# Retention in a fused three-stage kernel: the order of the state update and of the output of the step ahead of it

### What does this kernel compute?

```python
# q, k, v: (4 batches, 8 heads, 576 positions, 64)
scores = scale * np.matmul(q, k.transpose(0, 1, 3, 2))
gamma = 1.0 - 2.0 ** (-5.0 - np.arange(H, dtype=np.float32))
rel = pos[:, None] - pos[None, :]
Dmat = np.where(rel >= 0, gamma[:, None, None] ** rel[None, :, :], 0.0)
attn = np.matmul(scores * Dmat, v)
# then, on 2304 tokens of 512 features:
x = _moe_ref(attn_as_tokens, w_in, w_out, g_ln)   # 512 -> 1024 -> 512
return _moe2_ref(x, w_in2, w_out2)                # 512 -> 2048 -> 512
```

### Which lines change?

In each step the output of the step ahead is now issued before the step's update, on TensorE; ScalarE's copy of that output is issued before its copy of the state. No operation is added or taken away.

```diff
@@ ScalarE
             for b in range(BATCH):
                 for t in range(NT):
+                    if (b, t) != (0, 0):
+                        keep_x(*divmod(step(b, t) - 1, NT))
                     if t < UPDATES:
                         keep_state(b, t)
-                    if (b, t) != (0, 0):
-                        keep_x(*divmod(step(b, t) - 1, NT))
                     if (b, t) in WIN_HI_AT:
                         hi_win(WIN_HI_AT.index((b, t)))
             keep_x(BATCH - 1, NT - 1)
@@ TensorE
             for b in range(BATCH):
                 for t in range(NT):
                     scores(b, t)
+                    if (b, t) != (0, 0):
+                        retention_out(*divmod(step(b, t) - 1, NT))
                     if t < UPDATES:
                         updates(b, t)
-                    if (b, t) != (0, 0):
-                        retention_out(*divmod(step(b, t) - 1, NT))
             retention_out(BATCH - 1, NT - 1)
```

### What does the profiler show before the change?

One profiled execution on the slowest core, in us unless ns is written; L12 is line 12 of the kernel. 1 busy time (PEld: TensorE's weight loads), 2 busy tenths in 40 slices (PEclk: granted clock), 3 DMA queues, 4 the chain that ended last, 5 costly groups with the idle time before them and its releaser, 6 DMA issues.

```text
span 682.8 us, 10636 instructions
## 1 busy us (share of the span) xinstructions
PE 656.5 (96%) x4086; PEld 572.7 (84%) x4086; DVE 447.7 (66%) x689; ACT 269.2 (39%) x502; POOL 285.8 (42%) x221
## 2 busy tenths in 40 slices
PE   7998999999999999969999999999999999999996
PEld 4877887887887887969989998888889999988885
DVE  5665786084183264036999777799997777777774
ACT  1352566265264156133434333343334333333330
POOL 3376156756557037222444332344444422223331
PEclk9999999999999999998999999999999999999999
DMA  8995404674764406040445554554444558544412
GB/s 329 403 408 215 125 0 167 259 267 172 267 256 170 169 10 268 0 170 7 195 174 210 209 210 185 194 238 170 169 170 175 202 185 325 212 182 170 169 62 92
DMA packets 30865, 129.03 MB, mean 189 GB/s; under 512 B 2784, under 2 KB 12000, under 8 KB 22624
## 3 DMA queue, kind: packets, MB, share of 16 engines
q1 hardware_dynamic: 30384, 128.01, 48.4%
q10 hardware_dynamic: 432, 0.36, 0.2%
HBM read 100.57 MB, written 27.79 MB: 188 GB/s over the span
## 4 chain that ended last, share of the span: by engine, by line
PE 78%; ACT 8%; DVE 7%; issue 3%; DMA 1%; POOL 1%; SPq 0%; DVEq 0%; ACTq 0%; POOLq 0%
PE psum L1099 27%; PE psum L1081 24%; PE psum L1025 13%; PE psum L994 6%; PE psum L968 3%; PE psum L932 3%; DVE solu L779 2%; ACT junk L602 2%; ACT solu L596 2%; ACT lnT L613 2%; PE psum L946 2%; PE psum L962 1%; DMA qk<-qk 1%; DVE acc L880 1%; DVE gate L866 1%
## 5 line engine op out<-in xcount | busy, mean ns | idle before, releaser
L514 POOL TENSOR_TENSOR gs<-gate,gs 128x384 fp32r<-128x384 f32 x96 | 117.6, 1226 | 250.2 <-ACT gs L683 250.2
L1099 PE MATMUL psum<-o_ring,gs 128*128 128x512 f32 x864 | 202.4, 392 | 2.3 <-issue 2.3
L1099 PEld LDWEIGHTS psum<-o_ring,gs 128*128 128x128 f32 x864 | 162.9, 189 | 35.9 <-issue 2.7
L1081 PE MATMUL psum<-toks,w_ring 128*128 128x384 f32 x1008 | 182.4, 338 | 8.0 <-ACT kept L660 5.6
L1081 PEld LDWEIGHTS psum<-toks,w_ring 128*128 128x128 f32 x1008 | 178.3, 190 | 10.7 <-ACT kept L660 5.9
L994 PE MATMUL psum<-win,xs 128*128 128x512 f32 x432 | 103.1, 393 | 0.0
L683 ACT ACTIVATE gs<-gate 128x384 fp32r<-128x384 f32 x96 | 50.4, 525 | 128.9 <-DVE gate L868 128.8
L994 PEld LDWEIGHTS psum<-win,xs 128*128 128x128 f32 x432 | 79.8, 188 | 16.0
L1025 PE MATMUL psum<-lnT,wout 128*128 128x512 f32 x384 | 88.7, 391 | 3.6 <-DVE lnT L787 3.6
L868 DVE TENSOR_TENSOR gate<-sums,gate 128x384 f32<-128x384 f32 x72 | 88.2, 1225 | 2.5
L856 DVE TENSOR_TENSOR sums<-psum,kept 128x384 f32<-128x384 f32 x72 | 39.3, 555 | 75.3 <-PE psum L1081 75.3
(11 more groups left out here) (77 smaller groups left out, 606.4 us busy)
## 6 DMA issues: line engine op xcount, KB each, us to landing
w_ring<-w_by_pair SPq DMA_DIRECT2D x24, 1792.0 KB, 8.8
o_ring<-o_by_pair SPq DMA_DIRECT2D x24, 1024.0 KB, 4.8
w_by_pair<-pieces SPq DMA_DIRECT2D x8, 1792.0 KB, 6.6
kv<-kv SPq DMA_DIRECT2D x16, 512.0 KB, 13.7
o_by_pair<-outs SPq DMA_DIRECT2D x8, 1024.0 KB, 8.5
qk<-qk SPq DMA_DIRECT2D x15, 512.0 KB, 13.6
out<-acc SPq DMA_DIRECT2D x18, 256.0 KB, 6.8
outs_raw<-w_out SPq DMA_DIRECT2D x8, 512.0 KB, 5.4
```

The source lines that it names most:

```text
L514: pool.tensor_tensor(gs[i % 2][q][:, 1, :], gate[:, n % 2], gs[i % 2][q][:, 0, :].bitcast(F32), ALU.subtract).then_inc(gate_lo, 1)
L1081: last = pe.matmul(bank, w_ring[j][:, w, a, k, :], toks[g % 2][:, t, b, k, :], start=(first and k == 0 and (w, t) == (0, 0)), stop=(last_o ...
L1099: last = pe.matmul(ps_o[m % 4], gs[j][q][:, x, cols], o_ring[j][:, w, c, :], start=(c == 0 and (x, w) == (0, 0)), stop=(c == 1 and x == 1))
```

### What were the times without the change?

| what | before |
|---|---|
| time, median of three runs | 682.93 us (682.72 to 683.0) |
| the profiled execution: its own time / its span | 684.7 us / 682.8 us |
| granted TensorE clock, mean over the span | 0.988 |
| PE busy in the span | 656.5 us (96%) |
| DVE / ACT / POOL busy | 447.7 / 269.2 / 285.8 us |
| chain that ended last: share of PE | 78% |

### Did it help?

The edit hardly moved the run time (-0.47%).

The changed kernel takes 679.76 us (median of 6 runs, 679.41 to 680.83) against 682.99 us before (median of 6 runs, 682.72 to 684.18). The ratio is 0.9953, with a 95% interval of 0.994 to 0.9966: 3.2 us less, between 2.3 and 4.1 us.

The account below looks back on a forecast made before the run. The prediction took TensorE to bound the retention where not short of data. Gains of 0.65 and 1.8 us made 2.45 us less, 680.5 us; a possible uncaused wait made it 680.7 us, range 679.3 to 682.2 us.

Parts of the forecast that it names:

- State part behind the scores saves 0.16 us a step: TensorE, eleven of the retention's twenty steps: state part right behind the scores takes 0.44 us, against 0.60 us behind an update.
- Masked part and update side by side save 0.14 us a step: TensorE, the same eleven retention steps: masked part next to the update takes 0.88 us, against 1.02 us otherwise.
- Of the five shorter steps ahead of step (2,0) only 0.65 us can stay, as its queries come late: Retention before step (2,0): of 1.5 us gained, about 0.65 us stays, as GpSimd finishes that step's queries only at 37.50 us.
- The six shorter steps behind it pass in full, as GpSimd is over a microsecond ahead: Retention behind step (2,0): six gains, 1.8 us in all, should reach the end, with GpSimd over a microsecond ahead.
- The wait of 1.71 us without a cause may take some back: TensorE, inside a group of matmuls: a wait the profile doesn't explain may raise the time from 680.5 to 680.7 us.
- the rival: TensorE: closer matmuls meet the uncaused wait in more places, once more of that size or more; about 684.7 us, slower 0.05.

### Why was the prediction right in its sum and wrong in its parts?

**The outcome.** The kernel fell from 682.99 to 679.76 us, 3.2 us; 680.7 us had been forecast, with a range of 679.3 to 682.2 us. The direction, the place (the retention: 610.4 and 610.2 us behind it in the two traces) and roughly the size were right. Of the parts, one was right; that the sum came out within a microsecond was in part luck, as a gain that was put too high (shorter steps) and one that wasn't foreseen (waits that vanish) made up for each other.

**The main cause** is that putting the output ahead of the update takes away two kinds of TensorE's waits together. In a repeat of the kernel before, TensorE stood still for 2.92 us of the 32.65 us from the scores of step (2,0) to the end of the retention; in the changed kernel for 1.00 us of 30.29 us. So 1.92 us of the 2.36 us between these two traces are waits. They fall in the stretch in which the transfers keep all DMA engines busy (DMA share 1.02 to 1.03 from 40 to 60 us). The first stands ahead of the updates of steps (2,2) and (2,3), for values that VectorE decays slowly: 0.82 and 0.60 us in that repeat (0.13 us at most in the first trace, where waits of the second kind had made TensorE late). In the new order TensorE makes an output of 1.6 us in that time, and the two updates wait 0.10 and 0.14 us. The second stands at multiples of 124 matmuls (within four, in every trace): 0.50 and 0.99 us in that repeat, 0.77 and 1.71 us in the first trace. That the place goes by the count is shown (32 matmuls put in at the start moved it by 31); that TensorE waits there for its next block of instructions is inferred from 16 KB packets on the instruction queue, which end 1.2 to 1.6 us before it goes on. In the changed kernel no wait from step (2,0) on is longer than the 0.96 us for that step's queries; from 41 to 55.7 us GpSimd sets the pace. Neither alone does it: with the new order in steps (2,2) and (2,3) alone the kernel took 682.4 us against 683.16 us, within the uncertainty (ratio 0.9985 to 1.0009), and behind these steps it waited 0.95 and 1.26 us for blocks; with the new order everywhere else it took 681.48 us (ratio 0.9964 to 0.9987), and the two updates waited 1.70 and 0.60 us.

**"State part behind the scores saves 0.16 us a step": wrong.** The 0.44 us came from a tail's step, where the scores use tiles of 64*64 like the state part, and counted 14 of 16 matmuls. In a full step the scores use 64*128, and the state part took 0.60 us in either place.

**"Masked part and update side by side save 0.14 us a step": right.** Both use tiles of 128*64. The update took 0.47 us behind the masked part, 0.61 us behind the scores, and a step 3.18 instead of 3.33 us. So the sum per step was 0.15 us, not 0.30 us: 1.65 us over eleven steps, not 3.3 us. By the Trainium skill, "TensorEngine Tiling (Array Packing)", section "Key Properties", a change of tiling mode drains TensorE. The trace agrees with that for both pairs: the one that became equal in shape got shorter (0.61 to 0.47 us), the one that didn't stayed at 0.60 us.

**"Of the five shorter steps ahead of step (2,0) only 0.65 us can stay, as its queries come late": right for the queries, not for the rest.** With the new order in batches 0 and 1 alone the kernel took 682.73 us against 683.16 us, within the uncertainty. The queries of step (2,0) did cap the lead (TensorE waited 0.96 us for them in the changed kernel). A second thing that the argument didn't have was at work: the next block of instructions came earlier too, so that the wait inside step (2,0) was gone, and then the update of step (2,2) waited 1.62 us for its values.

**"The six shorter steps behind it pass in full, as GpSimd is over a microsecond ahead": wrong.** GpSimd was a microsecond ahead of a TensorE that waited. Once the waits had gone, TensorE caught up and stood 0.23 and 0.41 us for queries, at 46.6 and 55.7 us; from the scores of step (2,0) on TensorE's work got shorter by 0.44 us against the repeat, not by six times 0.15 us.

**"The wait of 1.71 us without a cause may take some back": the wrong way round.** In the changed kernel no such wait stands behind step (2,0), and that is part of the gain; nor did the rival come true that more of them would make the kernel slower (684.7 us). Calling it uncaused hid a regular thing: such waits come at multiples of 124 matmuls. That they would vanish here couldn't have been read from the order, though: with the new order and 32 tiny matmuls more at the start, which delayed TensorE's first steps by 2.7 us, they took 0.26, 0.64 and 1.28 us.

**The rival that shorter steps are the whole cause** falls with the kernel in which the update stays ahead of the output and only the two parts of the output change places: it had steps of 3.18 us like the changed one, but its retention ended at 69.80 us instead of 67.76 us, with waits of 1.71 and 0.75 us ahead of the two updates. **The rival that hidden waits for values are all of it** falls with the kernels in which GpSimd's splits of the weights come after all its decays, so that the decays of steps (2,2) and (2,3) weren't slow: the new order still needed 26.75 us from step (2,0) to the last tail's scores, the old one 30.43 us, of which one wait for values, at step (3,3), is 0.76 us.

**What stays open.** How the 3.2 us of the medians divide among the parts can't be said: the traces show one execution each, and the parts replace each other (the new order in steps (2,2) and (2,3) alone and everywhere else gain 0.8 and 1.7 us by their medians, the whole 3.2 us). When the new order does away with the waits for blocks, and when not, isn't shown. Nor is it shown why the new order's block ahead of step (3,2) came earlier: its packet began about a microsecond earlier after TensorE's entry into the block ahead of it, at the end of step (2,4) (4.1 us in the changed kernel, 5.0 us in the repeat of before). ScalarE's swapped copies weren't tried alone; no piece of ScalarE lies on the chain of either order between 36 us and the end of the retention.

### What carries over to other kernels?

Where an engine in order waits for an operand that is late by a microsecond or two, put work that is ready ahead of that wait; but look for the next wait in line first, because a gain that only reaches the next wait is worth nothing until that is gone too (here 0.8 us, within the uncertainty, for two steps alone, 3.2 us for all). Waits called "issue" inside a group of equal instructions deserve a count: if they repeat after a fixed number of instructions, the stream of instructions is the likely bound, and many small instructions beside full DMA queues can be dear. A price per instruction is taken from a row with the same tile shapes on both sides, not merely the same pair of lines.

### What did the hardware show that was not expected?

- **By all that the traces show, TensorE's instructions come over the DMA engines that move the data.** The page counts 32 packets, 0.52 MB, on the instruction queue, and 4086 matmuls with as many weight loads, 33 blocks of 248. From 25 us until the transfers ended, the packet of a block began 2.4 to 5.7 us, mostly about 4 us, after TensorE had entered the block ahead of it (over the traces of all kernels) and took about 1.1 us, and TensorE went on 1.2 to 1.6 us later where it had waited. In the kernel with the two changed steps it passed three such places at 40.29, 53.58 and 61.27 us: two blocks in 13.3 us, then one in 7.7 us. Between these places it worked 5.9 to 6.4 us for 124 matmuls (46.76 to 52.63 us, 53.58 to 60.01 us).
- **A VectorE operation took four times as long beside GpSimd.** In the changed kernel, from the timelines of VectorE and of GpSimd:

```profile
42.51 2.90 DVE L721 TENSOR_TENSOR kv<-kv,tables 128x512 f32<-128x512 f32 x1
```

```profile
42.49 2.36 POOL L452 TENSOR_TENSOR win<-win_raw,win 128x1024 fp32r<-128x1024 f32 x1
```

  The decay of the values began just behind GpSimd's split and ended at 45.41 us, 0.56 us after it; with the split moved away the same decay took 0.68 us. The Trainium skill, "SBUF — State Buffer", section "SBUF: two separate sides", says that a VectorE operation with two inputs from SBUF and a GpSimd operation that reads SBUF exclude each other for the whole instruction on a shared pair of ports. By that rule the decay would end at about 45.5 us, an estimate from the split's end and the 0.68 us, and the trace agrees.
- **The clock.** TensorE fell to the lower level behind a stand of 1.71 us in the retention of before (granted clock 0.72 in 54 to 60 us), and didn't behind stands of 1.71 and 1.70 us ahead of an update in two of the variants. So a wait of 1.7 us can cost that much in one execution and over 3 us in another (1.71 us, and 1.46 us more for the step behind it, in the first trace).
